# The low halves of the first expert's weights: from GpSimd inside attention's last chunk to VectorE behind attention

**Profiler page.** One profiled execution on the slowest core, in us unless ns is written; L12 is line 12 of the kernel. 1 busy time (PEld: TensorE's weight loads), 2 busy tenths in 40 slices (PEclk: granted clock), 3 DMA queues, 4 the chain that ended last, 5 costly groups with the idle time before them and its releaser, 6 DMA issues. The chain is left out here.

```text
span 934.4 us, 16420 instructions
## 1 busy us (share of the span) xinstructions
PE 853.9 (91%) x4941; PEld 754.2 (81%) x4942; DVE 404.7 (43%) x770; ACT 281.3 (30%) x592; POOL 280.1 (30%) x279
## 2 busy tenths in 40 slices
PE   0999999981999999999899499999999999999997
PEld 0898888871888889899798388888888888888886
DVE  8588889873232222322224555333233323322222
ACT  3434444321232222332222343222222222222221
POOL 8234335654357666645000601103003003000000
PEclk9999999965999999999999699999999999999999
DMA  6445478504897789966410200101001001000000
GB/s 250 131 124 167 144 252 239 142 18 165 242 290 218 235 258 272 286 166 218 156 39 34 76 1 21 42 1 34 28 0 34 29 0 34 28 0 0 29 1 28
DMA packets 55170, 103.48 MB, mean 111 GB/s; under 512 B 5920, under 2 KB 41120, under 8 KB 54368
## 3 DMA queue, kind: packets, MB, share of 16 engines
q0 software_dynamic: 20080, 57.55, 21.3%
q1 hardware_dynamic: 30960, 38.01, 12.6%
q10 hardware_dynamic: 4096, 7.51, 2.6%
HBM read 86.53 MB, written 16.32 MB: 110 GB/s over the span
## 5 line engine op out<-in xcount | busy, mean ns | idle before, releaser
L1455 PE MATMUL p_g<-wt 128*128 (+1 forms) x576 | 145.7, 395 | 2.3 <-issue 2.3
L1455 PE MATMUL p_v<-wt 128*128 (+1 forms) x576 | 142.9, 390 | 0.0
L1417 DVE TENSOR_TENSOR gh<-p_v,sg 128x512 f32<-128x512 f32 x72 | 49.8, 691 | 207.9 <-PE p_v L1455 199.8
L1455 PEld LDWEIGHTS p_v<-wt 128*128 128x128 f32 x576 | 108.3, 188 | 22.7 <-DVE gh L1417 0.2
L1455 PEld LDWEIGHTS p_g<-wt 128*128 128x128 f32 x576 | 106.1, 190 | 21.6 <-issue 2.7
L130 POOL TENSOR_TENSOR wt<-raw,wt 128x2048 f32 (+5 forms) x26 | 101.4, 3908 | 63.4 <-DMA wt<-in_w 44.6
L1177 PE MATMUL ep_h<-wt,exh 128*128 x310 | 95.8, 407 | 6.4 <-POOL wt L130 5.0
L1311 POOL DMA_INDIRECT yg<-ys_sorted,keep_pos x24 | 23.9, 995 | 224.8 <-PE gp_x L1444 217.8
L1467 PE MATMUL p_o<-wt,ghh 128*128 128x320 f32 x288 | 90.4, 314 | 0.5 <-DVE ghl L1419 0.5
L1468 PE MATMUL p_o<-wt,ghh 128*128 128x320 f32 x288 | 89.0, 309 | 0.0
L1469 PE MATMUL p_o<-wt,ghl 128*128 128x320 f32 x288 | 88.8, 308 | 0.0
(11 more groups left out here) (225 smaller groups left out, 1440.4 us busy)
## 6 DMA issues: line engine op xcount, KB each, us to landing
wt<-in_w POOLq DMA_DIRECT2D x8, 1280.0 KB, 9.9
raw<-in_w POOLq DMA_DIRECT2D x7, 1280.0 KB, 15.3
wt<-in_w POOLq DMA_DIRECT2D x8, 1024.0 KB, 6.0
raw<-in_w POOLq DMA_DIRECT2D x7, 1024.0 KB, 12.4
kv<-in_kv ACTq DMA_DIRECT2D x20, 320.0 KB, 3.1
xin<-xs_sorted SPq DMA_DIRECT2D x32, 192.0 KB, 3.5
ys_sorted<-ey SPq DMA_DIRECT2D x31, 192.0 KB, 1.9
ktk<-in_k SPq DMA_DIRECT2D x24, 180.0 KB
```

Source lines behind the costliest of these rows:

```text
L1455: last = nc.tensor.matmul(bank[:], w, x.rearrange("p u t -> p (u t)"), start=(i == 0), stop=(i == len(pairs) - 1))
```

**Starting point.**

| what | us |
|---|---|
| median of three runs (lowest, highest) | 931.6 (931.3, 936.99) |
| the profiled execution, its time and its span | 935.96, 934.4 |
| TensorE busy over the span | 853.9 (91%) |
| VectorE busy over the span | 404.7 (43%) |
| GpSimd busy over the span | 280.1 (30%) |
| GpSimd's subtractions for the first expert in the last chunk, each | 2.34, 2.35, 2.90, 2.90, and 2.34 for the remainder |
| a VectorE subtraction of raw minus high weights in the gated stage, 128x512 and 128x640, median | 0.689 and 0.827 |
| VectorE's wait for the last logits, ahead of `choose` | 3.42 |
| last four scatters, start of the last one, issue to landing | 221.28, 4.1 |

**Computes.**

```python
def _moe_ref(x, w_gate, w_output_gate, w1, w2):
    logits = x @ w_gate
    e_idx = np.argmax(logits, axis=1)
    ...
    for e in range(E):
        mask = e_idx == e
        h = np.maximum(x[mask] @ w1[e], 0.0)
        ye = h @ w2[e]
        out[mask] = gate_w[mask, None] * eom[mask, e, None] * ye

def reference(**kwargs):
    attn_out = _attn_ref(**attn_kwargs)
    x = attn_out.transpose(0, 2, 1, 3).reshape(B * S, H * D)     # 3072 x 320
    x = _moe_ref(x=x, **moe_kwargs)                              # 8 experts, 320 -> 1024 -> 320
    return _moe2_ref(x=x, **moe2_kwargs)                         # 320 -> 1536 -> 320
```

**Change tried.** GpSimd no longer makes the first expert's low halves. VectorE makes `lo1` ahead of the last `choose`, and the remainder's and `lo2` behind `tile_tables`, the last thing it does in attention's block. The later experts' low halves stay with GpSimd.

```diff
-def low_part(pool, nc, keep, e, j, at, n, lone, half=None):
+def low_part(pool, nc, keep, e, j, at, n, lone):
...
-    if half is not None:
-        size = dst.shape[1] // 2
-        dst, raw, high = (x[:, half * size:(half + 1) * size, :] for x in (dst, raw, high))
-    if n == 0 and not half:
+    if n == 0:
         pool.wait_ge(keep.hi_in, e * 64 + 64)
...
-    ins = nc.gpsimd.tensor_tensor(dst, raw, high.bitcast(F32), ALU.subtract)
-    if half != 0:
-        ins.then_inc(keep.w_ready, 1)
+    nc.gpsimd.tensor_tensor(dst, raw, high.bitcast(F32), ALU.subtract).then_inc(keep.w_ready, 1)
...
-                    if lows:
-                        if b == 0:
-                            pool.wait_ge(keep.raw_first, 48)
-                        low_part(pool, nc, keep, 0, 0, 0, b // 2, lone, half=b % 2)
-
...
-            chunk(NC - 1, lows=True)
+            chunk(NC - 1)
...
-            pool.wait_ge(old_done, NU + 1)
-            low_part(pool, nc, keep, 0, 0, 0, 2, lone)
             scatter(NC - 2, 2, 4)
...
+            def first_low(n):
+
+                part = slot_parts(keep, 0)
+                raw = raw_parts(keep.raw[0])[(0, 2, 1)[n]]
+                low, high = ((part["lo1"], part["hi1"]), (part["lo2"], part["hi2"]), (part["rem_lo"], part["rem_lo"]))[n]
+                dve.wait_ge(keep.raw_first, 48)
+                dve.wait_ge(keep.hi_in, 64)
+                nc.vector.tensor_tensor(low, raw, high.bitcast(F32), ALU.subtract).then_inc(keep.w_ready, 1)
+
...
                 unit(NC - 1, b, last=True)
+            first_low(0)
             choose(NC - 1)
             dve.wait_ge(upd_done, NU + 3)
             read_ranks(NC - 1)
             rows(NC - 1)
             tile_tables()
+            first_low(2)
+            first_low(1)
```

More of the change, by code:

```diff
@@ L497, in _, with chunk @@
                 pool.sem_inc(sem, free)
-            def chunk(c, highs=False, lows=False):
+            def chunk(c, highs=False):
                 for b in range(B):
```

**Outcome.** Faster: a run takes 0.82% less time than it did.

The changed kernel took 925.81 us (median of eleven runs, 922.2 to 929.91) against 933.32 us of the kernel before (929.6 to 936.99, also eleven); the ratio is 0.9918 with a 95% interval of 0.9898 to 0.9939. That is 7.5 us less. The ratios in this document compare the two sets of times and are not the quotients of the medians. The profiled execution of the changed kernel took 922.23 us with a span of 920.6, so the two traces lie 13.8 us apart, further than the medians.

A forecast was written before the change was run, and what follows sets the result against it. Attention was taken as bound by a TensorE, ScalarE and VectorE chain. The trace's -13 + 2.2 gave about -11 us; leaving out 4 us of the profiled execution's excess left -7 to -8: 924.0 us, range 917.5 to 928.5.

The forecast's parts named there:

- GpSimd, itself off the chain, stretches its neighbour's steps: Attention's last chunk: a 128x8 VectorE step took 3.20 us beside GpSimd's 2.34 us subtraction, losing some 3 us on the chain.
- 13 us to win in the trace, part of it through the clock: Last four units and final logits: 42.95 us would become 29 to 30; granted clock was 0.51 between 192 and 214 us.
- The first subtraction on VectorE hides in the wait for the last logits: Ahead of the last logits: an estimated 2.35 us subtraction falls into a 3.42 us wait, costing 0 to 0.3 us.
- The two behind the tables put off the experts by some 2 us: End of attention: subtractions of 1.24 and 2.9 us end near 227.3, releasing the experts some 2 us later.
- The median would give 7 to 8 us and not 11: Whole kernel: profiled 935.96 us against median 931.6; those 4 us, mostly half clock, come off the trace's gain of about 11.
- The strongest way to end slower: Last chunk's clock falls anyway and two trailing subtractions delay the experts by 4 us, giving 935 us; chance of slower 0.04.

**Why the prediction was right.**

The prediction was 924.0 us, with a range of 917.5 to 928.5, and the kernel took 925.81. That the difference came out so close (7.6 us forecast, 7.5 measured) is partly luck: two terms of the sum were off and cancelled in part, as said below. The main cause of the gain is that GpSimd's subtractions in attention's last chunk held up VectorE, which stands on the chain, and that TensorE, left waiting for 2.13 and 2.05 us, came back at half clock (0.50): with them put back into the changed kernel, beside VectorE's own, it took 936.41 us against 934.58 of the kernel before (ratio 1.0002), and with GpSimd merely standing still there in their place it took 926.9 (median of four, ratio 0.9899, level with the change; in one of the four, 933.26 us, GpSimd's wait grew so long that TensorE waited for it for 1.04 us and fell to half clock, 0.50).

- *GpSimd, itself off the chain, stretches its neighbour's steps.* Right. A VectorE step on a 128x8 tile (`den`) took 3.20 us and ended with GpSimd's subtraction of 2.34 us; one on 128x320 (`xo`) took 3.20 us beside a subtraction of 2.90. TensorE's two standstills, 2.13 and 2.05 us, ended with the `prb` that VectorE made late. Where nothing of GpSimd ran beside them such steps took 0.17 and 0.49 us. The products of scores and weights (`prb`), one input of which is TensorE's `p_s`, were not held up (0.56 us beside a subtraction of 2.35, 0.55 at 191.32 us of the changed kernel with nothing of GpSimd beside it). These are lines of the kernel before:

```profile
170.20 0.79 POOL L516 TENSOR_TENSOR old<-cst,dec_rows 120x369 f32<-120x369 f32 x1
...
175.10 1.20 PE L849 MATMUL p_y<-v,prb 128*128 128x41 f32 x6 [2.13 <-DVE prb L654]
...
178.11 2.35 POOL L130 TENSOR_TENSOR wt<-raw,wt 128x1024 fp32r<-128x1024 f32 x1
178.25 0.56 DVE L654 TENSOR_TENSOR prb<-p_s,wgt 128x384 f32<-128x384 f32 x1 [1.44 <-PE p_s L826]
...
187.26 2.90 POOL L130 TENSOR_TENSOR wt<-raw,wt 128x1280 fp32r<-128x1280 f32 x1
187.31 3.20 DVE L685 TENSOR_TENSOR xo<-ysum,x_all 128x320 f32<-128x320 f32 x1
...
192.37 1.40 PE L849 MATMUL p_y<-v,prb 128*128 128x41 f32 x6 [2.05 <-DVE prb L654]
...
208.93 0.17 DVE L684 TENSOR_SCALAR den<-ysum 128x8 f32<-128x8 f32 x1
209.01 0.49 DVE L685 TENSOR_TENSOR xo<-ysum,x_all 128x320 f32<-128x320 f32 x1
```

In these lines `xo` ended at 190.51 us, 0.35 us behind the subtraction beside it (190.16). `den`, from 170.13 us on, ended at 173.33, 0.03 us behind the subtraction, and lasted longer than that one instruction: it stood through `old` (0.79 us) and the subtraction behind it. What holds such a step up, and why not `prb`, the traces do not show.

- *13 us to win in the trace, part of it through the clock.* Right: from the logits ahead of the last four units to the last logits it was 42.95 us before and 29.63 after. The stretched steps alone are worth some 6 of them: with TensorE kept at full clock by products of no use, the kernel before still took 38.41 us there, against 30.03 in a second trace of the changed kernel, and 6.2 of these 8.4 us stand in the two units with the long steps, at a granted clock of 1.00 (the cost of the useless products is in them). The clock adds what it happens to add. TensorE stood still for 2.13 and 2.05 us behind the long steps and came back at half clock (0.50 from 176 to 178 us and from 194 to 214); behind the second one the clock stayed low to the chunk's end in one trace (0.51 from 192 to 214 us), and in another it recovered (0.91 from 195 to 205 us) and the stretch took 38.28 us.
- *The first subtraction on VectorE hides in the wait for the last logits.* Right: 2.28 us (estimated 2.35) in a wait that had been 3.42 us, and 1.46 us of the wait are left.
- *The two behind the tables put off the experts by some 2 us.* Wrong: the term measured 0. From the last logits to the experts' first instruction it was 14.85 us before and 14.86 after. Their length was right (4.08 us for both, estimated 4.14), and they did end 1.8 us behind the landing of GpSimd's last scatter (214.04 and 212.3 us). The prediction added behind them the same 2.9 us that stood behind that landing. But that way out belongs to GpSimd's own wait: with the subtractions on GpSimd behind its scatters, the experts came 2.72 us after GpSimd's last one, while VectorE's last one in the changed kernel ended 1.12 us ahead of the experts and still was not what they waited for. How much longer VectorE could have worked there at no cost is not shown.
- *The median would give 7 to 8 us and not 11, since the traced execution had a long stretch at half clock that the median had not.* The number was right (7.5 us measured), and a second trace of the kernel before had a chunk 4.7 us shorter through the clock, against the 4 us taken off. But the correction was too small, and for another reason as well. The traces lie 13.8 us apart and the medians 7.5, so some 6 us had to come off: the traced execution before lay 2.6 us above its median of eleven (935.96 and 933.32), and the traced one after 3.6 us below its own (922.23 and 925.81), which the prediction could not foresee. Without the delay of 2 us, which did not come, its own sum would have read -13 + 4, 9 us less. Outside the chunk, attention ahead of it took 169.9 to 174.6 us and the experts 288.0 to 296.0 in the traces of this study. Both spreads show between two traces of the changed kernel too (170.7 and 174.3, 288.5 and 292.6). Those 3.7 us of attention arise ahead of its first logits (41.87 and 45.56 us), where the third of TensorE's `p_s` products took 0.81 us in the one trace and 1.48 in the other. What makes that, and the experts' spread, stays open.

The strongest way to end slower was a clock that falls anyway and a delay of 4 us before the experts. Neither came: TensorE's clock was 1.00 from 165 to 192 us, and the delay was 0.

**What to carry to other kernels.**

An engine that is off the chain is not free if its instructions hold up a neighbour that is on it: look for VectorE steps on small tiles that take as long as the GpSimd instruction beside them (here 3.20 us beside 2.34 and beside 2.90). Before work is moved to the end of a stage, ask which engine's last action releases the next stage; work on another engine is free there as long as it ends early enough. Here 6.4 us of VectorE's work went in for nothing, one part in a wait and one beside GpSimd's last scatters (it ended 1.12 us ahead of the experts), while 12.5 us of GpSimd's gave the gain back. A price that runs over the clock can differ between executions, as here between 42.95 and 38.28 us; a trace shows one of them, so weigh its sum against the median before forecasting.

**What the runs showed of the hardware that was not expected.**

With GpSimd only held up, TensorE stood still for 1.04 us ahead of 178.53 us, half as long as at either place in the kernel before, and the granted clock behind it was 0.68 from 178 to 180 us, 0.50 from 180 to 198, 0.70 from 198 to 200 and 1.00 from 200 to 208, with TensorE busy throughout from 180 to 198 (18.00 us). Two units of attention took 13.00 and 11.29 us there, where the same two of the changed kernel, the second and the third of the last chunk, took 7.05 and 6.80.

Behind standstills of nearly one length, 2.05 us in the first trace of the kernel before and 2.04 in its second, with the same work around them, the clock was 0.50 from 194 to 214 us in the first, and in the second 0.50 from 194 to 196 and 1.00 from 198 to 206. A standstill was not always followed by half clock: in the experts' stage of the first of these traces TensorE stood still for 1.60 us ahead of 321.06 us and for 2.48 ahead of 449.94, and the clock was 1.00 from 238 to 508 us.

A VectorE step on a small tile lasted through two GpSimd instructions in a row (`den`, 3.20 us beside 0.79 and 2.34 in the kernel before; 0.17 with neither). GpSimd's issue of a scatter was longer in turn beside VectorE's 2.28 us subtraction: 1.63 us in the changed kernel, and 2.45 beside 2.29 in the trace with GpSimd's subtractions put back; with no subtraction beside it, in the trace with the subtractions on GpSimd behind attention, the same issue took 0.97 us. It had no effect on the way to the experts: 14.86 and 14.84 us in these two traces, against 14.85 before.
